# A radix search on VectorE: digits spread with their weight, and the bits found brought up to date behind the tests

## What was changed

The matrix that `spread` multiplies by is now `weighed`, a copy of the identity's first columns for each level, times 2 to the power of the level's shift (1 at the first level), so that the digit arrives already shifted. From the third level on the levels of the test are made in one instruction from the table, the digit and `base`, which holds the bits found so far with the sign's flip in it; the second level still uses `base` and `to_float`. Behind the tests of a level, `base` is brought up to date by one exclusive-or, which VectorE waits for. `descend` no longer joins the digit to `base`, `members` makes the threshold from `base` and the last digit, and the clearing of `base` is gone. Six multiplications that make `weighed` are added to `threshold_table`, which runs in the attention part.

```diff
+    weighed = kept("weighed", [P, NPASS, E], BF16)
...
@@ threshold_table
+        for n, shift in enumerate(SHIFTS):
+            dve.tensor_scalar(weighed[:, n, :], ident_bf[:, 0:E], 1.0 if n == 0 else float(2 ** shift), None, ALU.mult).then_inc(act_set, 1)
         dve.wait_ge(tabled, NPASS + 2)
-        dve.wait_ge(act_set, 3)
+        dve.wait_ge(act_set, 3 + NPASS)
@@ choose_all (and before the first search)
-            if half == 1:
-                link(r, dve.memset(base[:, :], 0))
@@ thresholds
-            if n > 0:
+            if n == 1:
                 link(r, dve.tensor_scalar(levels, thr_tab[:, n, LEVELS[n]], base[:, 0:1], to_float[:, 0:1], ALU.bitwise_or,
+                                          ALU.bitwise_xor))
+            elif n > 1:
+                link(r, dve.tensor_scalar(levels, thr_tab[:, n, LEVELS[n]], digit_of(r)[:, 0:1], base[:, 0:1], ALU.bitwise_or,
                                           ALU.bitwise_xor))
             for half in halves:
...
+            if n > 0:
+                link(r, dve.tensor_tensor(base[:, :], base[:, :], to_float[:, :] if n == 1 else digit_of(r), ALU.bitwise_xor))
+
+        def digit_of(r):
+            return psOut[1][:, 0:1].bitcast(I32) if isinstance(r, int) and r == 0 else digit[:, 0:1]
@@ descend
-            found = psOut[1][:, 0:1].bitcast(I32) if isinstance(r, int) and r == 0 else digit[:, :]
+            found = digit_of(r)
             if n == NPASS - 1:
                 link(r, dve.tensor_reduce(most[:, :], psR[:, SPREAD:SPREAD + E], AX.X, ALU.max))
                 link(r, dve.tensor_scalar(found, most[:, :], -1.0, None, ALU.add))
-            else:
-                link(r, dve.tensor_reduce(found, psR[:, SPREAD:SPREAD + E], AX.X, ALU.max))
-            link(r, dve.scalar_tensor_tensor(base[:, :], found, SHIFTS[n], base[:, :], ALU.logical_shift_left,
-                                             ALU.bitwise_or))
+                return
+            link(r, dve.tensor_reduce(found, psR[:, SPREAD:SPREAD + E], AX.X, ALU.max))
             if n == 0:
-                link(r, dve.tensor_scalar(flip[:, 0:1], base[:, :], 31, -1, ALU.arith_shift_right, ALU.bitwise_xor))
-                link(r, dve.tensor_scalar(to_float[:, :], flip[:, 0:1], -2 ** 31, None, ALU.bitwise_or))
+                step(dve.tensor_scalar(base[:, :], found, SHIFTS[n], None, ALU.logical_shift_left))
+                link(r, dve.tensor_scalar(flip[:, 0:1], found, SHIFTS[n], 31, ALU.logical_shift_left, ALU.arith_shift_right))
+                link(r, dve.tensor_scalar(to_float[:, :], flip[:, 0:1], -1, -2 ** 31, ALU.bitwise_xor, ALU.bitwise_or))
@@ members
-            step(dve.tensor_tensor(theta[:, 0:1], base[:, :], to_float[:, :], ALU.bitwise_xor))
+            step(dve.tensor_tensor(theta[:, 0:1], base[:, :], digit_of(r), ALU.bitwise_xor))
@@ spread (TensorE)
-            pe.matmul(psR[:, SPREAD:SPREAD + E], n_full[:, 0:1].to_broadcast([P, P]), ident_bf[:, 0:E], start=True,
+            pe.matmul(psR[:, SPREAD:SPREAD + E], n_full[:, 0:1].to_broadcast([P, P]), weighed[:, n, :], start=True,
                       stop=True).then_inc(spread_done, 1)
```

More of the change, by code:

```diff
@@ L1140, in vector @@
         first_tests(dve, slice(NT - 1, NT)).then_inc(above_ready, 2)
-        link(0, dve.memset(base[:, :], 0))
         finished(dve)
```

## The computation

```python
x = attn(q, k, v, i_gate, f_gate, o_gate)      # 3072 tokens x 320, gated recurrent attention
logits = x @ w_gate                            # 3072 tokens, E = 8 experts, cap = 3072 // 8
for idx in np.argsort(-logits.flatten()):      # greedy: best pair first
    tok, e = idx // E, idx % E
    if assigned[tok] >= 0 or counts[e] >= cap:
        continue
    assigned[tok] = e; counts[e] += 1
for e in range(E):
    mask = assigned == e
    out[mask] = np.maximum(x[mask] @ w1[e], 0) @ w2[e]
out = (sigmoid(out @ w_gate2) * (out @ w_val)) @ w_out
```

## The kernel as it stood

| what | value |
|---|---|
| median of 3 runs | 856.67 us (856.3 to 858.87) |
| the profiled execution: its time, its span | 857.54 us, 855.6 us |
| TensorE matmuls busy | 807.3 us (94% of the span) |
| VectorE busy | 544.3 us (64%) |
| ScalarE, GpSimd busy | 293.9 us (34%), 129.8 us (15%) |
| chain that ended last, by engine | PE 82%, DVE 8%, DMA 2% |
| stretch 175 to 204 us (first routing) | PE busy 10.27 us, DVE 19.91 us, granted TensorE clock 0.50 |
| stretch 300 to 855.6 us | PE busy 540.34 us, DVE 312.12 us, granted TensorE clock 1.00 |

### Its profile

How to read it: one execution, slowest core, us unless ns; L and a number is a source line. 1 busy time by engine, 2 the same in 40 slices (tenths; PEclk the granted TensorE clock), 3 DMA queues, 4 the chain that set the end, 5 groups by cost and what they waited for, 6 DMA issues and landing times.

```text
span 855.6 us, 17707 instructions
## 1 busy us (share of the span) xinstructions
PE 807.3 (94%) x6511; PEld 766.4 (90%) x6511; DVE 544.3 (64%) x1412; ACT 293.9 (34%) x554; POOL 129.8 (15%) x154
## 2 busy tenths in 40 slices
PE   6999999945899999999999999999999999999995
PEld 3899999942889999998999899989999999999995
DVE  7878798868667556746764676567556743653221
ACT  5545545422323421431243134213421432342221
POOL 3423333333001010200021010102010210101001
PEclk9999999955999999999999999999999999999998
DMA  7788877244203101300130022003101300320000
GB/s 137 150 170 160 173 163 159 71 126 123 63 20 107 39 25 50 104 19 15 49 113 24 0 87 75 23 18 106 38 23 49 103 18 16 102 63 24 1 1 23
DMA packets 126883, 60.54 MB, mean 71 GB/s; under 512 B 106544, under 2 KB 120112, under 8 KB 126832
## 3 DMA queue, kind: packets, MB, share of 16 engines
q1 hardware_dynamic: 124144, 51.21, 24.5%
q0 software_dynamic: 2688, 8.65, 2.8%
HBM read 50.80 MB, written 9.04 MB: 70 GB/s over the span
## 4 chain that ended last, share of the span: by engine, by line
PE 82%; DVE 8%; DMA 2%; issue 2%; ACT 1%; SPq 1%; POOL 1%; DVEq 0%; ACTq 0%; POOLq 0%
PE ps L1354 41%; PE psOut L1405 15%; PE ps L1382 8%; PE psR L1313 4%; PE psI L491 3%; PE psS L480 2%; PE psT L462 2%; PE psJ L497 2%; PE psX L522 2%; PE psE L472 1%; DMA raw<-in_moe_w_dram 1%; PE psX L516 1%; PE psR L1342 1%; DVE shared L922 1%; PE psU L507 1%
## 5 line engine op out<-in xcount | busy, mean ns | idle before, releaser
L1354 PE MATMUL ps<-x_hi,Wgv 128*128 128x384 f32 x960 | 280.6, 342 | 0.7 <-DVE x_lo L1061 0.7
L1354 PE MATMUL ps<-x_lo,Wgv 128*128 128x384 f32 x576 | 193.7, 336 | 0.0
L1354 PEld LDWEIGHTS ps<-x_hi,Wgv 128*128 128x128 f32 x960 | 176.5, 188 | 1.3 <-DVE x_lo L1061 1.3
L1405 PE MATMUL psOut<-Wo,h_hi 128*128 128x320 f32 x576 | 127.8, 308 | 0.0
L1210 ACT ACTIVATE h_hi<-ps 128x384 fp32r<-128x384 f32 x96 | 47.3, 492 | 184.3 <-DVE ps L1068 184.3
L1354 PEld LDWEIGHTS ps<-x_lo,Wgv 128*128 128x128 f32 x576 | 108.3, 188 | 0.0
L1405 PEld LDWEIGHTS psOut<-Wo,h_hi 128*128 128x128 f32 x576 | 98.9, 188 | 0.0
L1382 PE MATMUL ps<-h_hi,W 128*128 128x384 f32 x320 | 93.9, 346 | 0.0
L1354 PE MATMUL ps<-x_hi,W 128*128 128x384 f32 x320 | 88.2, 340 | 2.0 <-DVE x_lo L1034 1.1
L1405 PE MATMUL psOut<-Wo,h_lo 128*128 128x320 f32 x288 | 88.9, 309 | 0.0
L1068 DVE TENSOR_TENSOR ps<-results,ps 128x384 f32<-128x384 f32 x96 | 53.9, 562 | 49.2 <-PE ps L1354 46.5
(11 more groups left out here) (204 smaller groups left out, 1282.2 us busy)
## 6 DMA issues: line engine op xcount, KB each, us to landing
raw<-in_moe_w_dram SPq DMA_DIRECT2D x15, 512.0 KB, 4.3
raw<-in_moe_w_dram SPq DMA_DIRECT2D x16, 480.0 KB, 3.6
raw<-in_moe_w_dram SPq DMA_DIRECT2D x16, 256.0 KB, 3.7
q_raw<-in_q_dram SPq DMA_DIRECT2D x24, 160.0 KB, 2.6
k_raw<-in_k_dram SPq DMA_DIRECT2D x24, 160.0 KB, 3.2
v_aug<-in_v_dram SPq DMA_DIRECT2D x24, 160.0 KB, 3.4
o_raw<-in_o_gate_dram SPq DMA_DIRECT2D x24, 160.0 KB, 3.5
x_dram<-x_sb SPq DMA_DIRECT2D x24, 160.0 KB, 2.1
```

What stands on the lines that cost most here:

```text
L1354: ins = pe.matmul(out_ap, parts(w, cols), x[:, a, :], start=(k == 0), stop=(k == len(passes) - 1))
L1405: ins = pe.matmul(psOut[t][:, 0:DM], x[:, PS + s, cols], Wo[:, f, w, :], start=(f == 0 and n == 0), stop=(f == M2 - 1 and n == 2))
```

## On the chip

Slower: a run takes 1.3% more time than it did.

The changed kernel takes 869.9 us (median; 862.28 to 874.64), the kernel before 857.43 us (856.3 to 858.87): a ratio of 1.0126, 95% interval 1.0103 to 1.0149. It is slower by 1.3%, clear of the noise. The profiled execution took 868.48 us, its span 866.8 us. One execution of a later run, 880.48 us with the unused tile alone, counts as one in the slower state and is left out of that run's time and ratio.

A forecast was written before the change was run, and what follows sets the result against it. The prediction took VectorE and TensorE's alternation to bound the first search, and TensorE's work to cover later ones except six waits. 0.9 + 1.2 - 0.2 = 1.9 us gained gave 854.8 us, range 853.0 to 856.8.

The forecast's parts named there:

- strongest way to slower: Searches and attention part: PSUM scalar reads, updates holding up VectorE, multiplications in full; 2.7 us more, 859.4 us; slower 0.06.
- The first search: Search for the first expert's threshold, not covered by other work: 0.9 us taken as gained, about 1.5 if sel isn't held.
- five links: First search, between reduction and next test's levels: joining digit to found bits drops out at five levels, 1.0 us in all.
- an update that costs nothing: First search, behind each level's tests: base's update fits where VectorE sat idle for 0.60 us, so should cost nothing.
- the threshold's exclusive-or: Behind the first search: its 0.63 us read as waiting for GpSimd; with an operand in PSUM it may run through.
- met GpSimd's split: Behind the first search: sel, both operands in SBUF, may be held by GpSimd, moving 199.23 only to 198.53, 0.7 us.
- The later searches: Searches under TensorE's work: six tests keep it waiting, 5.4 us together; one link less before each gives 1.2 us.
- The multiplications: Attention part: six added on small tiles could cost 1.0 us if VectorE set the pace there; 0.2 us taken.

## Review

### Why the prediction was wrong

The main cause of the loss is not in the search. The change adds a tile of 96 bytes per partition, and with it the 160-byte rows of q and k, laid every 256 bytes, move from byte 32 of a block of 256 to byte 128, so that each runs over the block's end. With an unused tile of 96 bytes in its place and no other change the kernel took 865.4 us, not 857.78 (ratio 1.0113, 1.0026 to 1.02); with q and k alone moved in this way 865.86 us (1.013, 1.0068 to 1.0193). With the whole change, but its tile kept in spare columns so that nothing moved, it took 854.33 us (0.9954, 0.9942 to 0.9965).

- **What the sum left out.** The forecast was 0.9 + 1.2 - 0.2 = 1.9 us gained, 854.8 us. Every term was an instruction. The failed step is that an added tile was taken as free, with its six small multiplications as the only cost outside the search; its place in SBUF was the large term, with the first count of the search 11.47 us later in the trace. The forecast's strongest way to slower, reads from PSUM and updates that hold up VectorE, was not it: the levels with a scalar from PSUM took 0.32 us, where they took 0.31, and the later searches got faster.
- **How slower rows become 11 us.** The packets' times came to 91.1% of the 16 DMA engines' time in the first 165 us, not 73.9%. From the two shares over the span (28.0% of 861.6 us with the rows at byte 160, 24.5% of 855.6 us before) and 24 x 2 x 1024 rows, about 10 ns more for each row are estimated. With the transfers that full, a piece of a weight came late, and ScalarE waited 4.40 us for it, not 1.41. The copy of q and k behind it held TensorE for 1.98 us; TensorE was busy for 1.02 of 3 us, and the granted clock fell from 1.00 to 0.50 (from 2.4 to 1.2 GHz) until about 127 us: a group of eight matmuls that took 0.98 us took 1.50 us. The piece was worked on 5.35 us later than before and the next one 11.08 us later, so about half of the loss was there before the clock fell, and about half came while it was low. In all four kernels whose rows run over a block's end the granted clock fell between 90 and 120 us (0.84 in the changed one, 0.94 in the three others); in those whose rows do not it stayed at 1.00. The executions of the changed kernel spread with it, from 862.28 us at a mean clock of 0.973 to 874.64 us at 0.960; 0.973 is also the mean clock of the kernel before, so a loss of some 5 us is left without any lower mean clock. That the wait and the clock carry most of the loss is read from the traces; no run took the wait away with the rows left where they are.
- **The Trainium skill on this.** "DMA: Bandwidth & Descriptors", section "How a descriptor splits into AXI transactions", says by the vendor's account that a descriptor (the order to move one contiguous piece) is cut at blocks of 256 bytes, and tells it of reads. The runs agree for rows written to SBUF as to the block's end: 73.9% and 75.0% for rows at byte 32 and 64, 92.3% and 90.8% at 128 and 160. By that page of the Trainium skill a start away from a block's beginning costs beats (steps of 32 bytes) of its own; here that is small at most, since rows at byte 64 took 75.0% and no more time than those at 32 (ratio 0.9994).
- **A second loss from the place.** With all tiles but q and k moved by 96 bytes the kernel took 1.0014 (1.0005 to 1.0024) of the time, and the matmuls on x and Wgv took 2.2 us more in all. In the changed kernel this ate most of what the later searches gained: from the first expert's indices to the end it took 647.59 us, before 648.33 us, and with nothing moved 645.46 us. Wgv lies ahead of the added tile and the tiles of x behind it, so it is the place of x that changed; why it counts is open.
- **The first search, 0.9 us forecast.** With nothing moved it was 0.77 us shorter from the first count to the indices of the first expert (27.05 us, not 27.82), but the near hit is in part luck. The forecast counted five links at 0.20 us and an update that costs nothing, 1.0 us, and up to 0.5 us for the threshold's exclusive-or, and cut this to 0.9 in case `sel`, a later instruction with both operands in SBUF, met GpSimd's split. From the reduction to the next levels 0.20 us was indeed saved, but about half of it was lost behind the tests: VectorE took up TensorE's count 0.12 us after its end, not 0.04, with the update's own wait in between, and a level took 2.73 us, not 2.83. So the update cost about 0.09 us a level, and up to the exclusive-or 0.63 us came out in the changed kernel (17.82 us, not 18.45). With nothing moved it was 0.27 us, since one level took 3.08 us; why is open. The exclusive-or gave its 0.48 us in full: with an operand in PSUM it went through beside the split (0.15 us, not 0.63). In the changed kernel the whole stretch was 0.47 us longer, since the meeting came at another place than forecast: `sel` took 0.36 us as before, and `cand`, also with two operands in SBUF, took 1.68 us, not 0.24, to the split's end. "SBUF — State Buffer" of the Trainium skill, section "Who interferes with whom", says that a VectorE instruction with two inputs in SBUF contends with a GpSimd instruction that reads SBUF; both cases, the exclusive-or and `cand`, agree.
- **The later searches, 1.2 us forecast.** Mechanism right, size too small: with nothing moved 2.87 us were gained from the indices to the end (645.46 us, not 648.33). A round of the loop, from one expert's indices to the next, took 79.70 us and not 80.20; the forecast counted one wait of TensorE in each round and one link before it, 0.20 us. That wait fell from 0.88 to 0.61 us, and the count of the last level, which had been held up between its halves, took 0.78 and not 0.94 us.
- **The multiplications, 0.2 us forecast.** They took 0.96 us of VectorE at 35.81 us. With nothing moved the first count started at 180.19 us, before at 179.45. But in two kernels without the multiplications, whose q and k rows don't run over a block's end, it started at 177.97 and 179.93 us, so single traces show no cost clear of their spread.

### What to carry to other kernels

Before a change that adds a tile is costed by its instructions, work out which tiles it moves and where rows of DMA writes then lie: rows that fit into blocks of 256 bytes should start so that none runs over a block's end. A new small tile is safest in spare columns of another, as here. A place behind all others, or padding to 256 bytes, should do as well, but no run tried either with this change. And an unused tile of the same size in the kernel before separates its place from its work in one run. Where transfers take three quarters of their engines' time beside TensorE, as here, about 10 ns a row (an estimate) can end in an idle TensorE and a halved clock. And an instruction that is put into another engine's wait is not free if it brings a wait of its own: here that took back about half of the link that it replaced.

### What was not expected of the hardware

The place of a 160-byte row in its block of 256 bytes was worth 17 to 18 points of DMA time in this stretch (73.9% to 92.3% and 90.8%) at equal packets and bytes. The place of TensorE's operands showed too: with the tiles behind the gap, those of x among them, moved by 96 bytes, 1536 matmuls took 476.5 us, not 474.3. A wait of its own between the end of TensorE's count and VectorE's next step made the handover 0.12 us long, not 0.04.
